# A fused attention and mixture-of-experts kernel: attention from split products to plain fp32 products

### What does this kernel compute?

```python
scores = q @ k.T / sqrt(D)                                # per batch and head
keep = (key < n_global) | ((rel >= 0) & (rel < n_local))  # n_global 8, n_local 96
scores = where(keep, scores - slope_h * dist, -1e9)
a = softmax(scores); x = a @ v                            # rows of 8*64 = 512
xn = x / sqrt(mean(x*x) + 1e-6) * rms_g
x = (silu(xn @ w_gate) * (xn @ w_val)) @ w_out            # 512 -> 1536 -> 512
logits = x @ w_gate2 + log1p(exp(x @ w_noise)) * noise    # 8 experts
out[row] += weight * (relu(x @ w1[e]) @ w2[e])            # for the two highest
```

### Which lines change?

In attention all operands stay plain fp32: the high and low parts of q, k, v and of the probabilities go, with the instructions that made them. Each operand pair has one fp32 product. `values` writes side 0 to partitions 0 to 63 and side 1 to 64 to 127 of the same columns, so one copy of 128 partitions serves both, by ScalarE for even and by VectorE for odd pairs of units. The copy of the turned probabilities moves from ScalarE and VectorE to VectorE alone. GpSimd's `normalize` becomes one instruction with a broadcast operand; `far_bias` goes to ScalarE. v of pair m is loaded into the buffer that the products read, so its load waits for the values of pair m-2. The first row norm starts a unit earlier (RMS = 36), and the split of the first normed rows (`norm_high`, `norm_low`) moves into the end of attention. Outside attention: the sigmoid waits for the gate products alone (semaphore gg), `positions` and the next group's `rms` stand between the gate and the value products of an `up`, steps of the routing are fused, `ranks` comes before the first expert tile's halves, and the list of entries is read back on the sync queue.

```diff
@@ tensors
-        LOW_SLOTS = 31
+        LOW_SLOTS, MID_SLOTS = 12, 19
+            qT = sb("qT", [P, 2, S], F32, band_stack)
+            kT = sb("kT", [P, 2, QT, KS], F32, band_stack)
+            va = sb("va", [P, 2, QT - 1, 2, D], F32, band_stack)
+            bias = sb("bias", [P, H, BW], F32R, band_stack)
...
-        pT = sb("pT", [P, 2, 2, 4 * P], F32R, band)
+        pT = sb("pT", [P, 2, 4 * P], F32, band)
...
-        RMS = UB - 11
+        RMS = UB - 12
@@ TensorE: score, values
-                for g, (hq, hk) in enumerate(((0, 0), (0, 1), (1, 0))):
-                    for side in range(2):
-                        rows = slice(side * D, (side + 1) * D)
-                        last = nc.tensor.matmul(bank[w % 2 * 2 + side][:, 0:n], qT[rows, a, hq, i * P:(i + 1) * P],
-                                                kT[rows, a, hk].rearrange("p t c -> p (t c)")[:, keys],
-                                                start=False, stop=(g == 2))
+                for side in range(2):
+                    rows = slice(side * D, (side + 1) * D)
+                    last = nc.tensor.matmul(bank[w % 2 * 2 + side][:, 0:n], qT[rows, a, i * P:(i + 1) * P],
+                                            kT[rows, a].rearrange("p t c -> p (t c)")[:, keys], start=False, stop=True)
...
-                for side in range(2):
-                    blocks = [(vs, i, side)] if i == 0 else [(va, i - 1, 2 * side), (vs, i, 2 * side + 1)]
-                    o = bank[6][0:D, (w % 2 * 2 + side) * P:(w % 2 * 2 + side + 1) * P]
-                    for c, (vals, t, n) in enumerate(blocks):
-                        for g, (hv, hp) in enumerate(((0, 0), (0, 1), (1, 0))):
-                            last = nc.tensor.matmul(o, vals[:, a, hv, t, side, :], pT[:, w % 2, hp, n * P:(n + 1) * P],
-                                                    start=(c == 0 and g == 0), stop=(c == len(blocks) - 1 and g == 2))
+                blocks = [(rawv, i)] if i == 0 else [(va, i - 1), (rawv, i)]
+                for c, (vals, t) in enumerate(blocks):
+                    for side in range(2):
+                        n = side * len(blocks) + c
+                        last = nc.tensor.matmul(bank[6][side * D:(side + 1) * D, w % 2 * P:(w % 2 + 1) * P],
+                                                vals[:, a, t, side, :], pT[:, w % 2, n * P:(n + 1) * P],
+                                                start=(c == 0), stop=(c == len(blocks) - 1))
@@ GpSimd
-                for side in range(2):
-                    p = prob[:, w % 3, side, c:CW]
-                    last = nc.gpsimd.tensor_scalar(p, p, rinv[:, w % 4, side:side + 1], None, ALU.mult)
-                last.then_inc(s_norm, 1)
+                p = prob[:, w % 3, :, c:CW]
+                nc.gpsimd.tensor_tensor(p, p, rinv[:, w % 4].unsqueeze(2).to_broadcast([P, 2, CW - c]), ALU.mult)\
+                    .then_inc(s_norm, 1)
@@ VectorE: turned probabilities, end of attention
-                def low(w):
+                def copy_turned(w):
                     n = 2 * P if w % QT == 0 else 4 * P
-                    dve.wait_ge(s_ptH, w + 1)
-                    nc.vector.tensor_tensor(pT[:, w % 2, 1, 0:n], bank[4 + w % 2][:, 0:n],
-                                            pT[:, w % 2, 0, 0:n].bitcast(F32), ALU.subtract).then_inc(s_ptL, 1)
+                    dve.wait_ge(s_probT, w + 1)
+                    if w >= 2:
+                        dve.wait_ge(s_pv, w - 1)
+                    nc.vector.tensor_copy(pT[:, w % 2, 0:n], bank[4 + w % 2][:, 0:n]).then_inc(s_pt, 1)
...
+                copy_turned(UB - 1)
+                norm_low(dve, 0, 0)
+                norm_low(dve, 0, 1)
+                out_odd(UB // 2 - 1)
@@ ScalarE: copy to xT, end of attention
+            def out_even(g):
                 act.wait_ge(s_pv, 2 * g + 2)
...
+                nc.scalar.activation(xT[:, m % HP, bass.ds(m // HP * S + i * P, 2 * P)], bank[6][:, 0:2 * P], ACT.Copy)\
+                    .then_inc(s_xA, 1)
...
+                    if w == UB - 1:
+                        act.wait_ge(s_prepT, ROUNDS * PAIRS)
+                        norm_high(act, 0, 0)
+                norm_high(act, 0, 1)
@@ SP
-                for raw, src, landed in ((rawq, q, s_qk), (rawk, k, s_qk), (rawv, v, s_v)):
+                for raw, src in ((rawq, q), (rawk, k)):
...
+                if m >= 2:
+                    sp.wait_ge(s_pv, QT * (m - 1))
+                for side in range(2):
+                    sp.dma_start(rawv[:, a, :, side], v[b, 2 * hp + side].rearrange("(t p) d -> p t d", p=P))\
+                        .then_inc(s_v[a], 16)
                 if m == 3:
                     sp_zero(sp)
...
+                    if e == 1 and j == NP2 - 2:
+                        sp.wait_ge(sems["sc"], 16 * 2 * NT)
+                        sp.wait_ge(sems["xm"], 16 * NT)
+                        sp.dma_start(lst.rearrange("p n w -> p (n w)"),
+                                     slots_d.rearrange("(p n) w -> p (n w)", p=P)).then_inc(sems["slots"], 16)
@@ first MoE
-                    if kind == 0 and between is not None:
-                        between()
+                    if kind == 0:
+                        last.then_inc(sems["gg"], 1)
+                        if between is not None:
+                            between()
...
+                        if c == 3 and g >= 1:
+                            up(g, c + 1, between=lambda: positions(g - 1))
+                        elif c == 8 and g + 1 < NG:
+                            up(g, c + 1, between=lambda: next_rms(g))
...
-                act.wait_ge(sems["gv"], n + 1)
+                act.wait_ge(sems["gg"], n + 1)
@@ experts, VectorE
+                if ranks is not None:
+                    ranks()
+                if pieces and ranks is None:
                     expert_low(dve, *pieces[0])
```

More of the change, by code:

```diff
@@ L1021, in tile @@
                                             he[:, 0, c].bitcast(F32), ALU.subtract).then_inc(sems["heL"], 1)
[L1022 to L1023 removed]
+                    if half == 0 and ranks is not None:
+                        expert_low(dve, *pieces[0])
+                    if half == 1 and counts is not None:
+                        counts()
                     if pieces:
```

329 lines of the change are left out of this document (129 added, 200 removed).

### What does the profiler show before the change?

One profiled execution on the slowest core, in us unless ns is written; L12 is line 12 of the kernel. 1 busy time (PEld: TensorE's weight loads), 2 busy tenths in 40 slices (PEclk: granted clock), 3 DMA queues, 4 the chain that ended last, 5 costly groups with the idle time before them and its releaser, 6 DMA issues.

```text
span 876.1 us, 12144 instructions
## 1 busy us (share of the span) xinstructions
PE 804.5 (92%) x4330; PEld 655.3 (75%) x4330; DVE 411.0 (47%) x753; ACT 362.0 (41%) x666; POOL 293.7 (34%) x507
## 2 busy tenths in 40 slices
PE   5778887799999999999999986999999999999993
PEld 4667775588787878778788765888888888888882
DVE  6667878455443433433325472254526253644221
ACT  5667876443324312333114442254425344544221
POOL 6989996100000030000410243333433334333330
PEclk9999998899999999999999898999999999999998
DMA  9596531143001000010013435155626354645211
GB/s 178 162 264 139 130 71 31 52 144 96 1 1 49 0 1 1 1 48 1 16 47 96 157 102 134 37 169 139 183 46 189 63 158 132 186 110 124 41 35 19
DMA packets 77893, 77.81 MB, mean 89 GB/s; under 512 B 45870, under 2 KB 54718, under 8 KB 77840
## 3 DMA queue, kind: packets, MB, share of 16 engines
q1 hardware_dynamic: 70384, 64.16, 25.4%
q0 software_dynamic: 7456, 12.98, 8.3%
HBM read 60.22 MB, written 14.28 MB: 85 GB/s over the span
## 4 chain that ended last, share of the span: by engine, by line
PE 74%; POOL 9%; issue 6%; DVE 4%; DMA 2%; SPq 2%; ACT 1%; POOLq 0%; DVEq 0%; ACTq 0%
PE banks L462 24%; PE banks L949 15%; PE banks L484 10%; PE banks L914 8%; PE banks L927 8%; POOL prob L1316 4%; PE banks L904 1%; PE banks L923 1%; PE banks L943 1%; PE banks L1407 1%; POOL W L1306 1%; PE banks L1442 1%; POOL slots L364 1%; PE banks L1420 1%; PE banks L502 1%
## 5 line engine op out<-in xcount | busy, mean ns | idle before, releaser
L462 PE MATMUL banks<-XN,W 128*128 128x512 f32 x840 | 208.2, 402 | 8.6 <-ACT XN L550 5.2
L462 PEld LDWEIGHTS banks<-XN,W 128*128 128x128 f32 x840 | 160.0, 192 | 49.1 <-issue 7.0
L949 PE MATMUL banks<-W,XN 128*128 128x512 f32 x646 | 171.5, 400 | 0.9 <-DVE XN L1020 0.9
L949 PEld LDWEIGHTS banks<-W,XN 128*128 128x128 f32 x646 | 117.1, 188 | 24.1 <-DVE XN L1020 1.3
L364 POOL DMA_INDIRECT slots<-entry,slot_x x24 | 25.9, 1080 | 277.8 <-DVE slot_x L759 271.4
L1020 DVE TENSOR_TENSOR XN<-banks,XN 128x512 fp32r<-128x512 f32 x56 | 38.7, 692 | 123.2 <-ACT XN L983 123.2
L674 DVE TENSOR_TENSOR act_b<-act_b,banks 128x512 f32<-128x512 f32 x36 | 24.8, 688 | 143.7 <-ACT act_b L557 143.7
L927 PE MATMUL banks<-W,W_end 128*128 128x512 f32 x336 | 89.0, 400 | 0.0
L1316 POOL TENSOR_SCALAR prob<-prob,rinv 128x256 f32<-128x256 f32 (+1 forms) x96 | 83.2, 884 | 15.4 <-DVE rinv L1604 15.2
L914 PE MATMUL banks<-W,W_end 128*128 128x512 f32 x336 | 85.1, 404 | 2.7 <-DVE W_end L1008 2.7
L648 DVE TENSOR_TENSOR W<-stage,W 128x1024 fp32r<-128x1024 f32 x60 | 73.1, 1224 | 29.2 <-ACT W L642 28.4
(11 more groups left out here) (186 smaller groups left out, 1065.4 us busy)
## 6 DMA issues: line engine op xcount, KB each, us to landing
stage<-in_moe_w_dram SPq DMA_DIRECT2D x64, 512.0 KB, 3.6
W<-W SPq DMA_DIRECT2D x8, 480.0 KB, 4.0
rawq<-in_q_dram SPq DMA_DIRECT2D x16, 192.0 KB, 3.5
rawk<-in_k_dram SPq DMA_DIRECT2D x16, 192.0 KB, 4.1
rawv<-in_v_dram SPq DMA_DIRECT2D x16, 192.0 KB, 4.2
out_dram<-xT SPq DMA_DIRECT2D x1, 3072.0 KB, 11.7
moe_rows<-xT SPq DMA_DIRECT2D x12, 256.0 KB, 2.6
stage<-in_moe_w_gate_dram SPq DMA_DIRECT2D x4, 512.0 KB, 4.2
```

The source lines that it names most:

```text
L462: last = nc.tensor.matmul(bank[b0 + n % 2][:], up_weight(kind, hw, k, c), xn[:, hx, k, :], start=(m == 0 and k == 0), stop=(m == 2 and k = ...
L949: last = nc.tensor.matmul(bank[5][:], he[:, hh, k, :], w2_part(e, hw, k), start=(q == 1), stop=(q == 24))
```

### What were the times without the change?

| | |
|---|---|
| median of 3 runs | 880.08 us (879.28 to 880.44) |
| profiled execution | 877.89 us, span 876.1 us |
| TensorE (PE) busy | 804.5 us, 92% |
| VectorE (DVE) busy | 411.0 us, 47% |
| ScalarE (ACT) busy | 362.0 us, 41% |
| GpSimd (POOL) busy | 293.7 us, 34% |
| share of the chain that ended last | PE 74%, POOL 9%, issue 6%, DVE 4% |

### What did the forecast say?

GpSimd was taken to bound attention, with DMA at places and a chain of small steps at its end. Gains of 20 (attention), 7 (hand-over), 5 (first MoE) and 6 (experts' start) sum to 38, giving 841 us, range 823 to 857.

### Did it help?

New time over old: 0.9628, so faster.

The changed kernel takes **845.9 us** (median of 4 runs, 844.3 to 851.0) where the kernel before, on the same chip, takes 879.7 (878.4 to 880.4). The ratio is 0.9628, with a 95% interval of 0.9591 to 0.9664. The forecast was 841, its range 823 to 857. So the sign is right and the size nearly: 33.8 us gained where 39 were forecast.

What follows compares the result with a forecast made beforehand.

Steps and rivals of the forecast that it cites:

- Scores, 0.64 us: TensorE's attention unit: two fp32 score products replace six one-pass ones, three slots with neighbours overlapping, 0.64 us.
- I take 0.86, because today's value products, also 64 columns wide, go one by one: TensorE's attention unit: four fp32 value products, eight records of 128 columns one after another, 0.86 us.
- the rival's 0.53: Rival, value products side by side in attention: 0.53 us for 0.86, kernel at 831 us; chance 0.28.
- Turning, 0.41 us: TensorE's attention unit: transposes of the probabilities up to the value products take 0.41 us, read from the old timeline.
- An in-order engine fed by three others won't be full; I allow 8%: Attention pace: TensorE's 13.8 us a pair of heads gets 8% for bubbles, making 15 us.
- I put 3 us: Attention, output's zero fill queued before q and k of pair 4: they land at 65, wanted at 61; 3 us.
- The last rival (897): Rival in attention: weight loads lie open, every fp32 record pays its load, kernel slower at 897 us; chance 0.04.
- GpSimd's fused product: GpSimd in attention: normalisation over both sides as one 512-column instruction, 1.28 us; a pair 11.7 us, no longer the bound.
- both go: 7 us: Attention to first MoE: the 5.2 us idle and 1.9 us of slow clock both vanish, 7 us.
- The sign that I named: Hand-over: the MoE's first product should start within 1 us of attention's last values, which end at about 139 us.
- First MoE, 5 us: First MoE: earlier sigmoid and moved row-norm and rank products recover 5 of TensorE's 5.6 us idle.
- the experts' start, 6 us: Experts' start: entries 3.7 us earlier, read-back 0.7 shorter, most of 1.8 us slow clock gone; 6 us.

Runs made afterwards that it cites:

- split_one_normalize: The kernel before, split products kept, with GpSimd's one fused normalisation in place of two products: 869.2 us, ratio 0.9875.
- same_half: Changed kernel with value products ordered side 0, then side 1, both written to partitions 0 to 63 in columns of their own, two copies: 857.5 us, ratio 0.9731.
- side_outer: Changed kernel with a unit's value products ordered side 0, side 0, side 1, side 1, each side keeping its own partition half: 844.7 us, ratio 0.958.
- extra_turn: Changed kernel with each unit's transposes of the probabilities given twice into the same places: 855.7 us, ratio 0.9674.
- control: Changed kernel with only stated bounds for the two loaded tile counts, the base of comparison for the other variants: 844.8 us, ratio 0.9583.
- zero_behind_qk: Changed kernel with the output's zero fill issued behind q and k of pair 4 instead of ahead of them: 836.1 us, ratio 0.9495.
- after: The changed kernel itself, in its profiled execution, the slowest of its runs: 851.0 us, span 849.1; the median is 845.9 us.
- two_normalize: Changed kernel with GpSimd's old normalisation, two products with one scalar each, in place of the fused one: 845.9 us, ratio 0.9632.
- no_dense_pe: Changed kernel with TensorE's unexecuted fallback block for limits that do not fit the band left out: 840.0 us, ratio 0.9543.
- both: Changed kernel with the zero fill behind q and k of the fifth pair and TensorE's fallback block placed first: 836.5 us, ratio 0.9478.

### Why was the prediction right, and where it was not?

**What bounds, and the pace.** Right: GpSimd set it, TensorE sets it now. split_one_normalize shows the first half by itself (10.6 us from GpSimd alone, the split products kept), TensorE's full window the second.

**Scores, 0.64 us.** Right to the hundredth: 87.39 to 88.03.

**Values, "I take 0.86, because today's value products, also 64 columns wide, go one by one".** This step failed. They take 0.59, near the rival's 0.53, and same_half shows that the partition halves are the reason. The value products of before were no evidence, because they all wrote to partitions 0 to 63. The rule cited from the Trainium skill, TensorEngine Tiling (Array Packing), "Performance Considerations", that 64 output columns allow two tiles at a time, agrees with same_half against side_outer (1.02 against 0.59 us for a group of four).

**Turning, 0.41 us.** Mis-sized: 0.58. extra_turn parts it into 0.44 for the transposes and 0.14 ahead of the first fp32 product. I had carried a time from one row to another over a change of the instruction behind it. Values and turning together were put at 1.27 and are 1.17. That the sum of a pair, 13.8, meets the 13.86 measured is luck: a full unit without preparation takes 2.24 (control, 86.77 to 89.01) and not 2.30, 0.3 less in five, while the pair's first unit was put at 1.2 and takes some 1.5, and the preparation 1.2 instead of 1.1. With values one by one, as I chose them, a pair takes 16.2 (same_half).

**"An in-order engine fed by three others won't be full; I allow 8%".** Failed: 34.00 of 34.00 us. No wait of TensorE shows in the steady pairs. Its program issues scores three units ahead, which is the likely reason; no run changed that.

**The zero fill, "I put 3 us".** Mis-sized: 8.2 in the pair's stretch, 8.7 by zero_behind_qk. From the issue of the fill (put at 50, in after 47.90) k was forecast to land in 15 us and to be wanted in 11; it landed in 16.3 (64.20) and was wanted in 9.9 (57.8). That is 6.4 us idle, the same in control (61.65), and the other 1.8 is slow clock behind it. Faster pairs (1.1 each, six of them) and the dearer stall cancel: the last v is asked for behind the values of six pairs, in control at 107.53 us where their end was forecast for 107, in after at 112.20. The last two pairs gave 7 rather than 6.

**Weight loads.** The last rival (897) is out: it wanted a pair of 20.4 us, or a value record every 0.176 us, and the pair takes 13.86, the records of same_half start 0.11 apart. Loads don't lie open in steady attention. The rule of the Trainium skill, TensorE: Matmul & The Clock Gate, Part 3, "The mechanism", that an overlap needs another row group, is not borne out for these full-height products.

**GpSimd's fused product.** 1.04 us at 512 columns against 1.28 forecast, and no bound in the changed kernel; the old form would be (33.03 of 34.00 us in two_normalize).

**Hand-over, "both go: 7 us".** This is the step that failed and that the total shows: 1 us for 7. The wait for the normed rows went, and under it lay another: TensorE passing over its fallback block, 2.3 to 3.4 us in every run that had it there. In the kernel before its time would lie under the 5.22 us of waiting; no run separates the two there. And the slow clock did not go: from 112.00 to 143.50 us TensorE is busy 27.57 of 31.50 at a granted clock of 0.84, and the products behind the gap took 13.75 and 14.07 us (after, control). no_dense_pe puts the block's price at 4.8 us by the medians, 5.6 in the traces. The sign that I named, the MoE's first product within 1 us of the last values, is missed: 3.0 us in control, 3.3 in after.

**First MoE, 5 us, and the experts' start, 6 us.** The MoE gave 6.5: its idle time fell from 6.6 us to 1.3 (315.57 us with 308.94 busy, 309.08 with 307.81 in control), as I had it, and the products took 1.1 less. The start gave 6.0, the right size by the wrong terms. The entries came 5.2 us earlier rather than 3.7, the read-back nothing instead of 0.7, and the wait for the gathered rows fell from 5.91 only to 3.12 (4.98 in after), not under 2. The slow clock of the twelve products did not go: 4.55 us before, 4.75 in control and 5.28 in after. The other 3.2 us came ahead of that wait: TensorE had 3.9 us idle there before and 2.4 in control, and its products took 34.7 and 32.9 us.

With 1 for 7 at the hand-over the forecast would have been 847; that this is near the 846 measured rests on the cancelling errors above. The rival "side by side" had the right mechanism and, with 831, the wrong time, for it kept the short turning and the short stall.

### What carries over to other kernels?

When a change removes a wait, ask what the engine would do in that time without it: an unexecuted block that it must pass over, or a transfer queued ahead of the one it wants, can stand right behind. Price a step with the instruction that follows it in the new order, and look at the partitions that a product writes before taking its neighbours' pace for it. A large transfer with no deadline belongs behind the small ones that have one.

### What did the hardware show that I had not expected?

- Two fp32 products that write to different halves of the partitions run side by side, and in side_outer the second half's product started before one that stood ahead of it in the program; a group of four takes 0.59 us instead of 1.02.
- Passing over a block that is not executed cost TensorE 2.3 to 3.4 us between stages (eight profiled executions), and 4.7 us at the program's start (12.38 against 7.68).
- The granted clock came back at different times in executions of one kernel, after the same 6.4 us stall. Windows of 4 us from the stall's end, the second in after and in control (0.50 is 1.2 GHz, 1.00 is 2.4):

```profile
68.20:72.20 4.00, 4.00 (x19) 2.55 (x17) 1.31 (x4) 1.79 (x6) 1.65 (x3) 0.50 0.69 160
```

```profile
65.65:69.65 4.00, 4.00 (x29) 2.67 (x28) 1.58 (x5) 2.71 (x10) 2.57 (x4) 0.95 0.65 170
```

  In both TensorE was full from the stall's end on. The longer slow stretch is the 2.1 us by which the next pair differs (16.11 against 13.99).
- Near the end of attention TensorE idles 2.1 us ahead of a value product, in every run of the new attention (131.77 in after, 128.09 in no_dense_pe, 123.49 in both; 1.4 us in extra_turn) and not in the kernel before. The trace puts it down to "issue", but the product waits for VectorE's copy of the turned probabilities, and that copy ends at 131.67, 127.98, 123.39 and 143.64 us, each time 0.10 to 0.11 us ahead of the product. In after VectorE is at steps of the row norm (L424, L426, L433) and a maximum from 128.52 to 131.06 us, ahead of that copy. So the row norm's place in VectorE's program is the cause that the traces point to; no run moved it.
